# Two stacked MLP layers behind a gated attention on one Trainium2 core: the end of the first layer's output taken token group by token group

## The chip, the cores and the metric

The kernel runs on one core of one Trainium2 chip. The metric is the device time of one execution in microseconds (us). Its engines are named here as in the profile: PE is TensorE (PEld its weight loads), DVE is VectorE, ACT is ScalarE, POOL is GpSimd, SP is SyncE, which issues the transfers.

## The reference

Everything is float32. A gated linear attention with a running state gives 1536 rows of 320 numbers; two MLP layers follow.

```python
C = f_stab * C + i_stab * outer(v_t, k_t)          # per head, 8 heads of 40, over 768 steps, 2 batches
n = f_stab * n + i_stab * k_t
y_t = sigmoid(o_gate_t) * (C @ q_t) / max(|n @ q_t|, 1)
x = y.transpose(0, 2, 1, 3).reshape(1536, 320)
# layer 1: rms norm, then d_ff = 1536
xn = x / sqrt(mean(x * x) + 1e-6) * rms_g
x = (silu(xn @ w_gate) * (xn @ w_val)) @ w_out
# layer 2: d_ff = 2048
h = x @ w_in
out = (max(h, 0) + alpha * min(h, 0)) @ w_out2
```

## The kernel before

**Tiles.** The 1536 tokens are taken as four tiles (NT) of TW = 384, each of G = 3 groups of CH = 128. The first and the last tile are written out, the two between are two passes of one loop. In each tile two streams are woven together: the MLP of tile t, and the attention of tile t + 1. The last tile has no attention beside it.

**Precision.** Most matmuls of the MLP are fp32r ones. Each operand is split in a rounded part and what is left of it, and a product is made of three terms: high by high, high by low, low by high. A projection (`project`, lines 944 to 957) of one block of 128 hidden units is 8 matmuls with 384 moving columns, each with a weight load of its own; the five with the high part of the input come first, the three with the low part last. An output block (`accumulate`, lines 959 to 970) is 9 matmuls with 320 moving columns, three for each token group, into ACC[0], ACC[1] and ACC[2], three PSUM banks. Transposes and the attention's products of k and q, of p and v and of the state are plain float32.

**Layer 1** has J1 = 12 hidden blocks. Block j is `gate` j (8 matmuls into GV[0]), `val` j (8 into GV[1]) and `out1` j (9). For a block, ACT makes the tanh th1 of gate (line 516), DVE makes u (line 716) and, once val is there, hid (line 722); ACT rounds hid to the high part in hidT (line 494), POOL makes the low part (line 834), and the output block needs both.

**The crossing to layer 2.** The result of layer 1 lies in ACC as tokens by features and has to be the moving operand of layer 2. `x2` copies it to `tok`, a part of the array `shared` (ACT groups 0 and 2, lines 529 and 530; DVE group 1, lines 729 and 730). `x2T` transposes each group on PE (three transposes of 128 columns, line 1001) into GV[0], GV[1] and ACC[0], ACT rounds it to the high part of x2T (line 535), DVE makes the low part (line 734). Then `in` 0 can start; its low terms wait for all three groups.

**Layer 2** has J2 = 16 blocks. `in` j is 8 matmuls into GV[j % 2], `out2` j the 9 of the output. Its weights are streamed: per block ACT and DVE split a piece of `win` (lines 501 and 502; 708 and 709), ACT and POOL one of `w` (lines 510 and 826). DVE makes u and hid (lines 739 and 742). The splits of win for block j + 2 stand behind hid of block j on DVE. Those for blocks 0 and 1 stand behind val 11.

**The order** is the same list for all engines: `MLP` gives the MLP's steps, `ATT` the 40 of the attention, and `merged()` lays the attention's steps between them by the pairs in `MARKS` (so many attention steps done by such an MLP step). Each engine goes through the list and does its part of every step; semaphores tie them. Of the attention's steps of a group, `D0` and `D1` are decay masks (two matmuls of 512 columns each), `S` the products of k and q (16 matmul records, DVE makes pT from them, line 659), `state`, `inter` and `intra` what follows (`intra` is line 922), `norm` and `scale` the rms norm (xn, line 699).

```python
MLP = [("gate", 0), ("val", 0)]
for _j in range(1, J1):
    MLP += [("gate", _j), ("val", _j), ("out1", _j - 1)]
MLP += [("out1", J1 - 1), ("x2", 0), ("x2T", 0), ("in", 0), ("in", 1)]
for _j in range(2, J2):
    MLP += [("in", _j), ("out2", _j - 2)]
```

## Time and profile before

| what | value |
|---|---|
| median of the runs | 523.59 us (521.03, 523.59, 525.62) |
| the profiled execution's own time | 525.28 us |
| its span, first to last instruction | 523.5 us |
| PE, PEld, DVE busy | 494.2, 468.1, 359.5 us |
| ACT, POOL busy | 204.0, 233.3 us |

The span is what the trace shows; 1.8 us of the execution's own time lie around it. Busy times overlap: a PE matmul is counted until its modelled end, so the starts of the weight loads tell better when PE moved on.

### The profile page before, as it was taken

What the parts mean: (1) busy time and instruction counts of PE and PEld (TensorE: products, weight loads), DVE (VectorE), ACT (ScalarE), POOL (GpSimd) and SP (SyncE); (2) the same over time, 40 slices, a digit from 0 to 9 for tenths busy, and PEclk for the clock granted to TensorE, in tenths of its full rate; (3) what the DMA queues carried; (4) which work ended last, traced back from release to release, by engine and by line L of the source; (5) the groups of instructions that cost most, each with busy time, mean ns of one, the idle gap of its engine ahead of it and who ended that gap; (6) DMA issues with size and microseconds to landing.
All of it is one profiled execution on the core that took longest, in us unless ns stands there. A gap on an engine that the chain in (4) does not pass through costs nothing.

```text
span 523.5 us, 9899 instructions
## 1 busy us (share of the span) xinstructions
PE 494.2 (94%) x3113; PEld 468.1 (89%) x3113; DVE 359.5 (69%) x710; ACT 204.0 (39%) x508; POOL 233.3 (45%) x250
## 2 busy tenths in 40 slices
PE   5988889999999999999999999999999999998996
PEld 3877888998999999998998989998998999988995
DVE  7475598749989656438989656447989732248784
ACT  1331434444544323234553423233553422234452
POOL 3340357742755424331764524332664622225664
PEclk9565799999999999999999999999999999999999
DMA  7744642032442390002342392002333320004462
GB/s 121 174 86 56 154 152 92 3 86 55 111 109 84 101 159 19 1 1 57 97 119 68 91 164 45 0 0 52 78 111 90 86 64 2 0 4 101 120 139 95
DMA packets 80725, 41.14 MB, mean 79 GB/s; under 512 B 51548, under 2 KB 80684, under 8 KB 80684
## 3 DMA queue, kind: packets, MB, share of 16 engines
q1 hardware_dynamic: 80684, 40.65, 35.2%
q8 instruction: 19, 0.31, 0.3%
q14 instruction: 22, 0.18, 0.1%
HBM read 38.67 MB, written 1.97 MB: 78 GB/s over the span
## 4 chain that ended last, share of the span: by engine, by line
PE 40%; issue 25%; DVE 14%; POOL 11%; DMA 4%; ACT 2%; SPq 0%; POOLq 0%; DVEq 0%; ACTq 0%
PE bank L956 20%; PE bank L964 8%; POOL hidT L834 5%; POOL w L826 4%; PE bank L967 4%; PE bank L922 3%; DMA shared<-in_moe_w_in 2%; DVE win L709 2%; DVE u L739 2%; DMA shared<-in_moe_w_out 1%; POOL decay_rhs L801 1%; DVE hid L742 1%; PE bank L910 1%; PE bank L917 1%; PE bank L928 1%
## 5 line engine op out<-in xcount | busy, mean ns | idle before, releaser
L834 POOL TENSOR_TENSOR hidT<-hid,hidT 128x384 fp32r<-128x384 f32 x112 | 118.3, 1056 | 233.0 <-ACT hidT L494 232.1
L494 ACT CAST hidT<-hid 128x384 fp32r<-128x384 f32 x112 | 57.5, 513 | 142.8 <-DVE hid L722 91.8
L956 PE MATMUL bank<-x2T,win 128*128 128x384 f32 x512 | 100.5, 340 | 2.4 <-DVE win L709 1.6
L956 PEld LDWEIGHTS bank<-x2T,win 128*128 128x128 f32 x512 | 87.3, 188 | 4.7 <-DVE win L709 2.0
L716 DVE SCALAR_TENSOR_TENSOR u<-th,bank 128x384 f32<-128x384 f32 x48 | 26.6, 554 | 87.7 <-ACT th L516 84.8
L956 PE MATMUL bank<-xT,wg 128*128 128x384 f32 x384 | 76.6, 342 | 3.6 <-DVE u L716 2.8
L956 PE MATMUL bank<-xT,wv 128*128 128x384 f32 x384 | 76.0, 340 | 0.0
L964 PE MATMUL bank<-w,hidT 128*128 128x320 f32 x384 | 69.6, 316 | 5.1 <-POOL w L826 4.7
L956 PEld LDWEIGHTS bank<-xT,wg 128*128 128x128 f32 x384 | 66.8, 191 | 5.2 <-issue 3.1
L964 PEld LDWEIGHTS bank<-w,hidT 128*128 128x128 f32 x384 | 58.4, 188 | 12.1 <-POOL w L826 11.1
L956 PEld LDWEIGHTS bank<-xT,wv 128*128 128x128 f32 x384 | 67.0, 189 | 1.1 <-DVE hid L722 0.3
L826 POOL TENSOR_TENSOR w<-shared,w 128x320 fp32r<-128x320 f32 x60 | 54.7, 912 | 7.2 <-ACT w L510 7.2
L964 PE MATMUL bank<-wo,hidT 128*128 128x320 f32 x288 | 51.2, 313 | 0.0
L516 ACT ACTIVATE th<-bank 128x384 f32<-128x384 f32 x48 | 23.6, 491 | 59.5 <-PE bank L956 59.5
L739 DVE TENSOR_SCALAR u<-bank,alpha_sb 128x384 f32<-128x384 f32 x64 | 39.4, 616 | 10.2 <-PE bank L956 8.9
L964 PEld LDWEIGHTS bank<-wo,hidT 128*128 128x128 f32 x288 | 44.4, 188 | 1.1 <-ACT hidT L494 0.2
L708 DVE TENSOR_TENSOR win<-shared,win 128x256 fp32r<-128x256 f32 x64 | 38.1, 595 | 8.6 <-ACT win L502 8.1
L501 ACT CAST win<-shared 128x256 fp32r<-128x256 f32 x64 | 25.9, 404 | 42.7 <-DMA shared<-in_moe_w_in 22.0
L967 PE MATMUL bank<-w,hidT 128*128 128x320 f32 x192 | 38.5, 309 | 0.0
L742 DVE SCALAR_TENSOR_TENSOR hid<-bank,u 128x384 f32<-128x384 f32 x64 | 35.7, 558 | 2.2
L709 DVE TENSOR_TENSOR win<-shared,win 64x128 fp32r<-64x128 f32 x64 | 36.4, 568 | 0.9
L722 DVE SCALAR_TENSOR_TENSOR hid<-u,bank 128x384 f32<-128x384 f32 x48 | 26.5, 552 | 13.2 <-PE bank L956 11.1
(127 smaller groups left out, 679.3 us busy)
## 6 DMA issues: line engine op xcount, KB each, us to landing
shared<-in_moe_w_out SPq DMA_DIRECT2D x38, 320.0 KB, 5.4
shared<-in_moe_w_in SPq DMA_DIRECT2D x34, 256.0 KB
shared<-in_moe_w_in SPq DMA_DIRECT2D x34, 128.0 KB
q_in<-in_q SPq DMA_DIRECT2D x12, 160.0 KB, 4.4
k_in<-in_k SPq DMA_DIRECT2D x12, 160.0 KB, 4.7
v_in<-in_v SPq DMA_DIRECT2D x12, 160.0 KB, 4.7
o_in<-in_o_gate SPq DMA_DIRECT2D x12, 160.0 KB, 4.3
shared<-in_moe_w_gate SPq DMA_DIRECT2D x6, 256.0 KB
```

What stands on the lines that cost most here:

```text
L494: a.copy(hidT[:, i % NH, 0], hid[:, i % 2]).then_inc(s_hid_hi, 1)
L708: vec.tensor_tensor(win[:, p, NB:2 * NB], win_raw[:, pair, 0:NB, cols], win[:, p, 0:NB].bitcast(F32), ALU.subtract)
L709: vec.tensor_tensor(win[REM:P, p, 2 * NB], win_raw[REM:P, pair, NB, cols], win[REM:P, p, 2 * NB].bitcast(F32), ALU.subtract).then_inc(s_wi ...
L716: vec.scalar_tensor_tensor(u[:, :], th1[:, :], 1.0, GV[0][:, 0:TW], ALU.add, ALU.mult).then_inc(s_u, 1)
L722: vec.scalar_tensor_tensor(hid[:, p], u[:, :], 0.5, GV[1][:, 0:TW], ALU.mult, ALU.mult).then_inc(s_hid, 1)
L739: vec.tensor_scalar(u[:, :], GV[p][:, 0:TW], 0.0, alpha_sb[:, j:j + 1], ALU.min, ALU.mult).then_inc(s_leak, 1)
L742: vec.scalar_tensor_tensor(hid[:, p], GV[p][:, 0:TW], 0.0, u[:, :], ALU.max, ALU.add).then_inc(s_hid, 1)
L826: gp.tensor_tensor(w2[:, p, 1], w2_raw[:, pair, p], w2[:, p, 0].bitcast(F32), ALU.subtract).then_inc(s_w2_lo, 1)
L834: gp.tensor_tensor(hidT[:, i % NH, 1], hid[:, i % 2], hidT[:, i % NH, 0].bitcast(F32), ALU.subtract).then_inc(s_hid_lo, 1)
L956: last = te.matmul(dst, w[:, blk, col:col + P], x[:, part, xb, :], start=(n == 0), stop=(n == len(terms) - 1))
L964: te.matmul(ACC[g][:, 0:DM], hidT[:, i % NH, 0, g * CH:(g + 1) * CH], w, start=(first and m == 0), stop=False)
L967: last = te.matmul(ACC[g][:, 0:DM], hidT[:, i % NH, 1, g * CH:(g + 1) * CH], w_hi, start=False, stop=final)
```

## The change

Block numbers are counted from 0. One more gate and val pair stands ahead of the first output block, so that in the whole of layer 1 `out1` runs two blocks behind instead of one. `out1` 10 and 11 are gone; their 18 matmuls are now `tail` 0, 1 and 2, one for each token group, each with blocks 10 and 11 (six matmuls: high, high, low of block 10, then of block 11). ACC[g] is complete after `tail` g. The copies to `tok` follow each tail, the transposes are now three steps `x2T` 0, 1, 2 and go into ACC instead of GV. `in` 0 is taken in three steps of 128 columns (`in0` 0, 1, 2), `in` 1 in one of 128 and one of 256 (`in1` 0 and 1). For the other engines `in0` 2 and `in1` 1 are the old steps `in` 0 and `in` 1 (`DONE`). The first two splits of win move ahead: that of block 0 behind val 10, that of block 1 between gate 11 and val 11. MARKS is new: attention step S of group 1, which stood before `out1` 10, and state, inter and intra of group 1 come later in the list.

```diff
-MLP = [("gate", 0), ("val", 0)]
-for _j in range(1, J1):
-    MLP += [("gate", _j), ("val", _j), ("out1", _j - 1)]
-MLP += [("out1", J1 - 1), ("x2", 0), ("x2T", 0), ("in", 0), ("in", 1)]
+MLP = [("gate", 0), ("val", 0), ("gate", 1), ("val", 1)]
+for _j in range(2, J1):
+    MLP += [("gate", _j), ("val", _j), ("out1", _j - 2)]
+
+MLP += [("tail", 0), ("tail", 1), ("x2T", 0), ("tail", 2), ("x2T", 1), ("in0", 0), ("x2T", 2), ("in0", 1), ("in1", 0), ("in0", 2), ("in1", 1)]
+DONE = {("in0", 2): ("in", 0), ("in1", 1): ("in", 1)}
...
-MARKS = [(0, 0), (5, 0), (34, 22), (35, 23), (37, 24), (38, 25), (57, 37), (58, 37), (68, 38), (69, 40), (71, 40)]
+MARKS = [(0, 0), (5, 0), (33, 21), (44, 22), (45, 24), (62, 37), (63, 37), (73, 38), (74, 40), (76, 40)]
...
-        X2BANK = [GV[0], GV[1], ACC[0]]
+        X2BANK = ACC
...
                     dve.wait_ge(s_hid, BACK + JA * t + j)
                     vec.scalar_tensor_tensor(u[:, :], th1[:, :], 1.0, GV[0][:, 0:TW], ALU.add, ALU.mult).then_inc(s_u, 1)
+                    if j == J1 - 1:
+                        split_win(t, 1)
                 elif what == "val":
...
-                    if j == J1 - 1:
+                    if j == J1 - 2:
                         split_win(t, 0)
-                        split_win(t, 1)
...
-            def project(dst, w, x, col, first_of=None, t=None):
+            def project(dst, w, x, col, first_of=None, t=None, cols=slice(0, TW)):
...
-                            pe.wait_ge(s_x2_lo, G * t + G)
-                    last = te.matmul(dst, w[:, blk, col:col + P], x[:, part, xb, :], start=(n == 0), stop=(n == len(terms) - 1))
+                            pe.wait_ge(s_x2_lo, G * t + cols.stop // CH)
+                    last = te.matmul(dst, w[:, blk, col:col + P], x[:, part, xb, cols], start=(n == 0), stop=(n == len(terms) - 1))
...
+                elif what == "tail":
+
+                    g, at = j, slice(j * CH, (j + 1) * CH)
+                    for i in (J1 - 2, J1 - 1):
...
+                        pe.wait_ge(s_hid_hi, BACK + JA * t + i + 1)
+                        for m in range(2):
+                            te.matmul(ACC[g][:, 0:DM], hidT[:, i % NH, 0, at], wo[:, m, i, :], start=False, stop=False)
+                        pe.wait_ge(s_hid_lo, BACK + JA * t + i + 1)
+                        last = te.matmul(ACC[g][:, 0:DM], hidT[:, i % NH, 1, at], wo[:, 0, i, :], start=False, stop=(i == J1 - 1))
...
+                elif what in ("in0", "in1"):
+
+                    i = int(what[2])
+                    cols = slice(j * CH, TW if (what, j) == ("in1", 1) else (j + 1) * CH)
+                    pe.wait_ge(s_win_lo, J2 * t + i + 1)
+                    pe.wait_ge(s_x2_hi, G * t + cols.stop // CH)
+                    last = project(GV[i][:, cols], win[:, i], x2T, 0, "in", t, cols)
+                    if cols.stop == TW:
+                        last.then_inc(s_in_mm, 1)
```

ACT has the same two moves of split_win as DVE.

PE at the crossing of the first tile, before. L964 and L967 are output blocks, L910, L928, L917 and L922 the attention's S, state, inter and intra, L1001 the transposes, L956 projections (here `in` 0 to 2), L886 the attention's transposes of q.

```order
L910 MATMUL bank<-qT,kT 128x128 x8
L964 MATMUL bank<-wo,hidT 128x320 x6
L967 MATMUL bank<-wo,hidT 128x320 x3
L928 MATMUL bank<-v_in,kw 104x82 x4
L964 MATMUL bank<-wo,hidT 128x320 x6
L967 MATMUL bank<-wo,hidT 128x320 x3
L917 MATMUL bank<-C,qT 128x82 x4
L1001 MATMUL bank<-ident,shared 128x128 x9
L922 MATMUL bank<-v_in,pT 128x41 x8
L956 MATMUL bank<-x2T,win 128x384 x16
L886 MATMUL bank<-ident,q_in 104x128 x4
L956 MATMUL bank<-x2T,win 128x384 x8
```

The same place now, from the end of `tail` 1 on. L1010 and L1012 are the tails, L1020 the transposes, L960 projections, L914, L932 and L921 the attention's S, state and inter.

```order
L1012 MATMUL bank<-wo,hidT 128x320
L1020 MATMUL bank<-ident,shared 128x128 x3
L1010 MATMUL bank<-wo,hidT 128x320 x2
L1012 MATMUL bank<-wo,hidT 128x320
L1010 MATMUL bank<-wo,hidT 128x320 x2
L1012 MATMUL bank<-wo,hidT 128x320
L1020 MATMUL bank<-ident,shared 128x128 x3
L960 MATMUL bank<-x2T,win 128x128 x8
L1020 MATMUL bank<-ident,shared 128x128 x3
L960 MATMUL bank<-x2T,win 128x128 x24
L914 MATMUL bank<-qT,kT 128x128 x8
L960 MATMUL bank<-x2T,win 128x256 x8
```

The 16 wide matmuls are now 32 of 128 columns and 8 of 256; the attention's steps that stood among output blocks and transposes come behind them.

DVE at the end of layer 1 of the first tile, before (L716 u, L722 hid, L699 the norm's xn, L708 and L709 the splits of win; L659 is the attention's pT):

```order
L716 SCALAR_TENSOR_TENSOR u<-th,bank 128x384
L722 SCALAR_TENSOR_TENSOR hid<-u,bank 128x384
L708 TENSOR_TENSOR win<-shared,win 128x256
L709 TENSOR_TENSOR win<-shared,win 64x128
L708 TENSOR_TENSOR win<-shared,win 128x256
L709 TENSOR_TENSOR win<-shared,win 64x128
L659 TENSOR_TENSOR pT<-bank,dx 128x4x128 x2
```

The same place now (L719 u, L727 hid, L710 and L711 the splits, L701 xn, L733 the copy of group 1):

```order
L727 SCALAR_TENSOR_TENSOR hid<-u,bank 128x384
L710 TENSOR_TENSOR win<-shared,win 128x256
L711 TENSOR_TENSOR win<-shared,win 64x128
L719 SCALAR_TENSOR_TENSOR u<-th,bank 128x384
L710 TENSOR_TENSOR win<-shared,win 128x256
L711 TENSOR_TENSOR win<-shared,win 64x128
L701 SCALAR_TENSOR_TENSOR xn<-xa,stat,grow 128x320
L727 SCALAR_TENSOR_TENSOR hid<-u,bank 128x384
L733 COPY shared<-bank 128x320
```

A split of win and, where there is attention, xn stand between u and hid of block 11; nothing stands between hid and the copy.

## Rows read from the trace of the kernel before

**Rows 1.** The page: busy time by engine, and the granted clock in 40 slices.
```profile
PE 494.2 (94%) x3113; PEld 468.1 (89%) x3113; DVE 359.5 (69%) x710; ACT 204.0 (39%) x508; POOL 233.3 (45%) x250
...
PEclk9565799999999999999999999999999999999999
```

**Rows 2.** Timeline of tile 2's crossing (columns: start us, us, engine line, operation).
```profile
351.55 0.55 DVE L699 SCALAR_TENSOR_TENSOR xn<-xa,stat,grow 128x320 f32<-128x320 f32 x1
...
355.95 0.97 PEld L910 LDWEIGHTS bank<-qT,kT 40*128 40x128 f32 x16 [0.25 <-issue]
...
360.43 1.29 DVE L659 TENSOR_TENSOR pT<-bank,dx 128x512 f32<-128x512 f32 x2
...
361.18 0.97 PEld L917 LDWEIGHTS bank<-C,qT 104*128 104x128 f32 x8 [0.74 <-DVE pT L659]
...
362.71 0.64 PEld L1001 LDWEIGHTS bank<-ident,shared 128*128 128x128 f32 x6 [0.32 <-DVE shared L730]
...
363.32 1.86 PEld L922 LDWEIGHTS bank<-v_in,pT 128*128 128x128 f32 x16
...
365.10 2.74 PEld L956 LDWEIGHTS bank<-x2T,win 128*128 128x128 f32 x16
...
368.87 1.34 PEld L956 LDWEIGHTS bank<-x2T,win 128*128 128x128 f32 x8 [0.52 <-issue]
...
370.63 0.88 PEld L964 LDWEIGHTS bank<-w,hidT 128*128 128x128 f32 x6 [0.43 <-POOL w L826]
```

**Rows 3.** Timeline of the last tile's crossing, same columns.
```profile
464.29 1.40 PEld L956 LDWEIGHTS bank<-xT,wv 128*128 128x128 f32 x8
...
464.66 0.49 ACT L516 ACTIVATE th<-bank 128x384 f32<-128x384 f32 x1 [1.54 <-PE bank L956]
465.18 0.56 DVE L716 SCALAR_TENSOR_TENSOR u<-th,bank 128x384 f32<-128x384 f32 x1 [2.61 <-ACT th L516]
465.68 0.94 PEld L964 LDWEIGHTS bank<-wo,hidT 128*128 128x128 f32 x6
...
466.11 0.55 DVE L722 SCALAR_TENSOR_TENSOR hid<-u,bank 128x384 f32<-128x384 f32 x1 [0.37 <-PE bank L956]
466.58 0.48 PEld L967 LDWEIGHTS bank<-wo,hidT 128*128 128x128 f32 x3
...
467.28 1.02 POOL L834 TENSOR_TENSOR hidT<-hid,hidT 128x384 fp32r<-128x384 f32 x1 [3.07 <-ACT hidT L494]
...
467.62 0.40 ACT L501 CAST win<-shared 128x256 fp32r<-128x256 f32 x1
...
467.93 0.29 ACT L502 CAST win<-shared 128x128 fp32r<-128x128 f32 x1
468.36 0.45 PEld L967 LDWEIGHTS bank<-wo,hidT 128*128 128x128 f32 x3 [0.21 <-POOL hidT L834]
...
468.60 0.29 DVE L709 TENSOR_TENSOR win<-shared,win 64x128 fp32r<-64x128 f32 x1
...
468.92 0.43 DVE L708 TENSOR_TENSOR win<-shared,win 128x256 fp32r<-128x256 f32 x1
...
469.46 0.31 PEld L1001 LDWEIGHTS bank<-ident,shared 128*128 128x128 f32 x3 [0.66 <-ACT shared L530]
...
470.35 0.64 PEld L1001 LDWEIGHTS bank<-ident,shared 128*128 128x128 f32 x6 [0.58 <-DVE shared L730]
...
471.87 2.72 PEld L956 LDWEIGHTS bank<-x2T,win 128*128 128x128 f32 x16 [0.88 <-issue]
...
473.56 0.62 DVE L739 TENSOR_SCALAR u<-bank,alpha_sb 128x384 f32<-128x384 f32 x1 [1.09 <-PE bank L956]
...
475.46 1.34 PEld L956 LDWEIGHTS bank<-x2T,win 128*128 128x128 f32 x8 [0.87 <-DVE win L709]
```

**Rows 4.** Line 922, the shortest, median and longest matmul.
```profile
L922 PE MATMUL bank<-v_in,pT x192: 198/283/415, 20.6 to 394.9; 128*128 128x41 f32 x192
```

**Rows 5.** VectorE in 125.6 to 184 us (columns: stretch, us, busy).
```profile
125.60:184.00 58.40, 50.23 (x94) 1.00 0.37 97
```

More of the change, by code:

```diff
@@ L512, in mlp @@
             def mlp(what, j, t):
+                what, j = DONE.get((what, j), (what, j))
                 if what == "gate":
@@ L516, in mlp @@
                     a.activation(th1[:, :], GV[0][:, 0:TW], ACT.Tanh, scale=0.5).then_inc(s_th1, 1)
+                    if j == J1 - 1:
+                        split_win(t, 1)
                 elif what == "val":
                     round_hidden(t, j)
-                    if j == J1 - 1:
+                    if j == J1 - 2:
                         split_win(t, 0)
-                        split_win(t, 1)
-                elif what == "x2":
-                    act.wait_ge(s_y_out, 16 * t + 16)
-                    for g in (0, 2):
-                        if g:
-                            act.wait_ge(s_out_mm, BACK + JA * t + J1)
-                        else:
-                            act.wait_ge(s_acc_mm, 4 * t + 1)
-                        a.copy(tok[:, g, 0:DM], ACC[g][:, 0:DM]).then_inc(s_x2_act, 1)
-                        a.copy(tok[:, g, DM:DUP], ACC[g][:, DM - REM:DM]).then_inc(s_x2_act, 1)
+                elif what == "tail" and j != 1:
+                    if j:
+                        act.wait_ge(s_out_mm, BACK + JA * t + J1)
+                    else:
+                        act.wait_ge(s_y_out, 16 * t + 16)
+                        act.wait_ge(s_acc_mm, 4 * t + 1)
+                    a.copy(tok[:, j, 0:DM], ACC[j][:, 0:DM]).then_inc(s_x2_act, 1)
+                    a.copy(tok[:, j, DM:DUP], ACC[j][:, DM - REM:DM]).then_inc(s_x2_act, 1)
                 elif what == "x2T":
                     act.wait_ge(s_in_mm, BACK + J2 * t)
-                    for g in range(G):
-                        act.wait_ge(s_x2T_mm, BACK + G * t + g + 1)
-                        a.copy(x2T[:, 0, :, g * CH:(g + 1) * CH], tri(X2BANK[g])).then_inc(s_x2_hi, 1)
+                    act.wait_ge(s_x2T_mm, BACK + G * t + j + 1)
+                    a.copy(x2T[:, 0, :, j * CH:(j + 1) * CH], tri(X2BANK[j])).then_inc(s_x2_hi, 1)
                 elif what == "in":
@@ L711, in mlp @@
             def mlp(what, j, t):
+                what, j = DONE.get((what, j), (what, j))
                 if what == "gate":
@@ L722, in mlp @@
                     vec.scalar_tensor_tensor(hid[:, p], u[:, :], 0.5, GV[1][:, 0:TW], ALU.mult, ALU.mult).then_inc(s_hid, 1)
-                    if j == J1 - 1:
+                    if j == J1 - 2:
                         split_win(t, 0)
-                        split_win(t, 1)
-                elif what == "x2":
+                elif what == "tail" and j == 1:
                     dve.wait_ge(s_acc_mm, 4 * t + 2)
@@ L731, in mlp @@
                 elif what == "x2T":
-                    for g in range(G):
-                        dve.wait_ge(s_x2_hi, G * t + g + 1)
-                        vec.tensor_tensor(x2T[:, 1, :, g * CH:(g + 1) * CH], tri(X2BANK[g]), x2T[:, 0, :, g * CH:(g + 1) * CH].bitcast(F32), ALU.subtract).then_inc(s_x2_lo, 1)
+                    dve.wait_ge(s_x2_hi, G * t + j + 1)
+                    vec.tensor_tensor(x2T[:, 1, :, j * CH:(j + 1) * CH], tri(X2BANK[j]), x2T[:, 0, :, j * CH:(j + 1) * CH].bitcast(F32), ALU.subtract).then_inc(s_x2_lo, 1)
                 elif what == "in":
@@ L828, in mlp @@
             def mlp(what, j, t):
+                what, j = DONE.get((what, j), (what, j))
                 if what == "in" and j:
@@ L1003, in mlp @@
                 elif what == "in":
                     pe.wait_ge(s_win_lo, J2 * t + j + 1)
-                    if j == 0:
-                        pe.wait_ge(s_x2_hi, G * t + G)
-                        pe.wait_ge(s_x2_lo, G * t + 1)
-                    elif j >= 2:
-                        pe.wait_ge(s_hid, BACK + JA * t + J1 + j - 1)
-                    project(GV[j % 2][:, 0:TW], win[:, j % 2], x2T, 0, "in" if j == 0 else None, t).then_inc(s_in_mm, 1)
+                    pe.wait_ge(s_hid, BACK + JA * t + J1 + j - 1)
@@ L1011, in mlp @@
+                    project(GV[j % 2][:, 0:TW], win[:, j % 2], x2T, 0).then_inc(s_in_mm, 1)
                 elif what == "out2":
```

20 lines of the change are left out of this document (14 added, 6 removed).

## The prediction

> **What bounds the kernel now.** First the page's busy times and the clock [rows 1]: PE is busy 94% of the span, its weight loads 89%, and the granted clock is in its top tenth from the sixth of the 40 slices on (lower only in slices two to five, ahead of the first MLP tile). So PE sets the pace, and there are two ways to win: take work from PE, or close a hole in it. Holes are read in the timeline, at the idle time in brackets behind the weight loads. At a crossing to layer 2 beside attention [rows 2] they are 0.74 us (inter waits for pT), 0.32 (transposes wait for the copy of group 1), 0.52 (`in` 2 waits for its split of win) and 0.43 (the first `out2` waits for its weights): 2.0 us, at each of three such crossings. At the last crossing [rows 3] no attention fills in: 0.21, 0.66, 0.58 and 0.88 before `in` 0, then 0.87 before `in` 2. That is all the change can close: about 3 x 2.0 + 2.3 + 0.9 = 9 us of 525.
>
> **What it adds on PE.** The tails hold the same 18 matmuls, the transposes are the same nine, so the only new PE work is in `in` 0 and 1. Before: 16 weight loads with 384 moving columns from 365.10 to the 367.8 at which the loads after them begin, 2.72 us, 0.17 each [rows 2, 3]. Now: 32 matmuls of 128 columns and 8 of 256, each with its own full weight load. What a narrow fp32r matmul costs, no row shows; bounds from both sides:
> - Low: the attention's S, 128 moving columns, 16 records in 0.97 us [rows 2], 0.06 each. But its operands fill only 40 of the rows, in two halves by turns, so two can be at work together. The new ones fill all 128.
> - Near: a full 128 by 128 load with a short moving side. Line 922 has only 41 moving columns and still takes 1.86 us for 16, 0.11 each; the transposes, 128 columns, 0.64 us for 6, 0.10 to 0.11 [rows 2]. A load of this size seems to be the floor. I take 0.11.
> - High: line 922 is plain float32, and its 96 matmuls of the program stand as 192 records [rows 4], two per matmul: 0.22. If a narrow fp32r matmul ran like a plain float32 one, it would cost that.
>
> Wide ones give the slope: 320 columns take 0.155 (nine in 0.90 + 0.48 us, [rows 3]), 384 take 0.172, so 256 take 0.138 (estimate), and the same line at 128 gives 0.104, near the 0.11. Work added per tile: 32 x 0.11 + 8 x 0.138 - 2.72 = +1.9 us; 0.3 at the low end, 5.4 at the high end.
>
> Here the Trainium skill speaks against my floor. "TensorE: Matmul & The Clock Gate", section "Back-to-back issue gap", gives a sustained 81 ns per pair of load and matmul at 128 columns; the section "LDWEIGHTS (loading the stationary operand)" of the same page gives columns / 1.2, that is 107 ns for a load, whatever the rows. The trace's 0.11 [rows 2] agrees with the second; with 81 ns the sum below would be 3.7 us less (128 x 0.029), 527.0 in all.
>
> **What it adds as a wait.** `tail` 0 needs both parts of hid 11, and DVE now makes the split of win for block 1 between u and hid of block 11. I put the last tile together from rows 3, on the old clock. Gate 11 is issued by 464.29. ACT's tanh ends at 465.15, DVE's u at 465.74, ACT's split follows the tanh (0.40 + 0.29) to 465.85, DVE's split of 0.43 + 0.29 ends at 466.6, hid starts there instead of at 466.11. POOL's low part started 1.17 after hid's start and PE went on 1.08 after that: 468.9. PE: val 11 to 465.68, `out1` 9 takes 1.38, to 467.06, the first five matmuls of `tail` 0 take 0.78, to 467.84. So PE stands 1.06 us for the low part of block 11, where it stood 0.21 before; all of tail 1 and the transposes are queued behind it.
>
> From there: `tail` 0 done 469.05, `tail` 1 (6 x 0.155) 469.98, transposes 0.32, 470.3 (the copy is no later: before, 1.10 us lay between the release at 468.36 and the transposes at 469.46), `tail` 2 471.25, transposes 471.57, `in0` 0 (8 x 0.11) 472.45, transposes 472.77, then `in0` 1, `in1` 0, `in0` 2, 24 x 0.11, 475.41. DVE started on `in` 0 0.33 us after its last load (471.87 + 8 x 0.17 = 473.23, DVE at 473.56): now 475.74. The split for `in` 2 is behind that as before, and the weights of `out2` too. The last tile therefore loses 2.2 us, although its copies are overlapped: PE must now do tail 2, all narrow matmuls and a third of `in` 1 before `in` 0 is whole. With 0.06 it would still lose about 0.6, with 0.22 5.7.
>
> **Tiles 0 to 2.** Added work +1.9. Removed holes -2.0, if all go: inter no longer stands ahead of the transposes, S, state, inter and the rest of `in` 1 stand ahead of `in` 2 and cover the 1.9 us from `in` 0 to its split (473.56 to 475.46 in rows 3). New: the wait in `tail` 0, 1.1 (xn, 0.55, also stands before hid here; the two mask matmuls now behind val 11 give about as much back). Inter behind S waits for pT (1.29 for two), which queues behind u, hid and the split of `in` 0: 0.3, estimate. And S, state, inter move from a stretch where DVE has room to one where it is busy 50.2 of 58.4 us [rows 5]: 0.2. Sum +1.5 per tile, 4.5 for three.
>
> **Start of layer 1.** Gate 2 now follows val 1 with no output block between. Gate 1 to u takes until 465.74 in rows 3, a val until 465.68: about 0.1 of a wait at each start, 0.4 for four. The deeper lag helps nothing there, since in layer 1 PE doesn't wait for hidT except at its end (the 0.21).
>
> **Moved at nothing.** The tails' copies cost ACT and DVE what they did, and both are idle there. SP's reload of win is released by both splits of block 1, which come one to two us earlier; the next split needs it only two pairs later. `tok` and the ACC banks for the transposes add no wait: `out2` 0 is far behind them.
>
> Sum: 4.5 + 2.2 + 0.4 = +7.1 us. Against the profiled execution's 525.28 that is 532.4; the median of the runs is 1.69 lower, so I state 530.7, 1.4% slower. A measurement tells about 1%, 5.2 us, from no change.
>
> **The rivals.**
> - *A, as forecast*: 530.7, own range 527 to 534 (the wait in tails, pT and DVE's crowd each may be half or double). Chance 0.45.
> - *B, a narrow fp32r matmul runs in the passes of plain float32*: +0.11 on each of 128 of them, +14.1, 544.8. For it: two records per plain float32 matmul, and no row of fp32r under 320 columns. Against: one record each at 320 and 384 and a straight line through both. 0.27. "FP8 and Floating Point Precision", section "TensorE Precision Notes", gives true float32 four passes and the reduced form as one read cut to fewer bits, with nothing on width; by that B has no ground, and the trace agrees in that fp32r is one record, but at wide ones only.
> - *C, not slower: a load of 128 columns is hidden behind the matmul before it*, so that a narrow one costs 0.06 to 0.085. Place: the 32 of each tile. At 0.06 it gives back 6.4 us, 524.3; at 0.085, 3.2, 527.5. It decides from about 0.095 down, where the loss falls under 1%. For it: S. Against: line 922. 0.17, of which 0.04 lie over 1% faster (with the new wait covered as well).
> - *D, DVE becomes the bound in layer 2*: pT's 1.29 in each of three tiles falls on a DVE that is already 86% busy, +3.9, 534.6. Against: PE's holes there are for POOL's weights more than for DVE. 0.11.
>
> Faster by over 1%: 0.04. Within 1%: 0.13 of C and 0.15 of A, 0.28. Slower by over 1%: 0.30 of A, B and D, 0.68. The range reaches to C's low end and B, 524 to 546.
>
> **What would show it.** The records of 128 columns of `in`: spacing 0.11 (A), 0.22 (B), under 0.095 (C). A weight load in `tail` 0 that waits about 1 us for POOL's hidT in every tile. From val 11's first load to DVE's u of `in` 0 in the last tile: 9.27 us before, 11.4 now. Holes of 0.74, 0.52 and 0.43 gone in tiles 0 to 2; if POOL's or DVE's waits further on in layer 2 grow by over 1 us per tile, D. The forecast is wrong if the crossing in tiles 0 to 2 takes less PE time than before, or if hid 11 isn't late.

## The result and the profile after

The changed kernel takes 536.13 us in the median (four runs, 534.31 to 537.6) against 522.31 (four, 520.33 to 525.62): ratio 1.0256, interval 1.019 to 1.0323. It is slower, as forecast, by 13.8 us where 7.1 was forecast; the forecast time was 530.7, the range 524 to 546. Two losses that the prediction did not have account for most of the rest. A median here takes all runs of a kernel, a ratio with its interval leaves out the slow ones, over 1.5% above the fastest, so the two can differ by some tenths of a per cent.

The page, against [rows 1]: busy PE is only 3.5 us more, the span 12.3 us more (535.8). PE's clock shows a new dip in the middle, slice 24, and the instruction queue q8 moved 29 packets where the page of before has 19.

```profile
PE 497.7 (93%) x3209; PEld 474.3 (89%) x3209; DVE 352.9 (66%) x710; ACT 204.0 (38%) x508; POOL 230.0 (43%) x250
...
PEclk9955999999999999999999979999999999999999
...
q8 instruction: 29, 0.48, 0.4%
```

The two traces are best cut where PE loads its first weights of gate 0 of a tile. All profiled executions of this study stand in the table; "start" is everything ahead of tile 0's gate 0, which no edit but the paddings of e9 to e11 touches (the same 207 weight loads in all fourteen traces).

| us of the profiled execution | start | tile 0 | tile 1 | tile 2 | tile 3 | span |
|---|---|---|---|---|---|---|
| before | 55.4 | 124.0 | 119.3 | 120.5 | 104.3 | 523.5 |
| after | 51.3 | 132.1 | 124.1 | 123.8 | 104.4 | 535.8 |
| e1 splits back | 48.0 | 127.7 | 123.8 | 122.0 | 103.7 | 525.2 |
| e2 before, splits ahead | 50.8 | 123.3 | 118.4 | 119.3 | 103.8 | 515.6 |
| e3 before, narrow | 52.3 | 126.1 | 123.5 | 121.9 | 107.1 | 531.0 |
| e4 wide | 55.7 | 132.4 | 120.3 | 121.3 | 104.3 | 534.0 |
| e5 before, lag two | 50.8 | 125.1 | 118.6 | 119.9 | 103.7 | 518.1 |
| e6 before, narrow outside the loop | 51.7 | 125.8 | 122.4 | 120.7 | 105.9 | 526.5 |
| e7 late lag | 51.0 | 126.1 | 123.9 | 122.4 | 104.9 | 528.3 |
| e8 wide, splits back | 52.0 | 126.8 | 119.6 | 120.8 | 103.6 | 522.8 |
| e9 before, 48 waits | 52.3 | 124.7 | 122.3 | 119.4 | 104.9 | 523.5 |
| e10 narrow, 160 waits | 64.9 | 125.8 | 120.6 | 121.6 | 104.7 | 537.6 |
| e11 splits back, 170 waits | 64.3 | 127.1 | 120.7 | 121.8 | 104.7 | 538.5 |
| e12 the best try | 47.9 | 124.6 | 118.4 | 119.5 | 102.6 | 513.1 |

So after loses 8.1, 4.8, 3.3 and 0.2 us in the four tiles, 16.4 in all (worked out before rounding), and its span is only 12.3 more because its start happened to be 4.0 us shorter. The start differs from one execution to the next by as much (last section), so the tiles tell more than a single span does. Still, each tile is read from one trace, and the clock enters there too. The lower clock of the start reaches into tile 0 by different amounts: from the first load of gate 0 to that of gate 1 it is 4.2 us in before, 4.1 in after and 5.0 in e1, e8 and e12, on the same work. And e9's tile 3 is 0.7 us longer than that of before with the same computing instructions, with some 3.4 us at the lower clock in it. Differences under 1 us between two tiles are therefore only indications.

**The last crossing**, the answer to [rows 3], timeline of after (columns: start us, us, engine line, operation):

```profile
476.12 0.56 DVE L719 SCALAR_TENSOR_TENSOR u<-th,bank 128x384 f32<-128x384 f32 x1 [0.38 <-ACT th L519]
...
477.05 0.29 DVE L711 TENSOR_TENSOR win<-shared,win 64x128 fp32r<-64x128 f32 x1
477.37 0.55 DVE L727 SCALAR_TENSOR_TENSOR hid<-u,bank 128x384 f32<-128x384 f32 x1
...
478.55 1.00 POOL L838 TENSOR_TENSOR hidT<-hid,hidT 128x384 fp32r<-128x384 f32 x1 [3.40 <-ACT hidT L496]
...
479.60 0.19 PEld L1012 LDWEIGHTS bank<-wo,hidT 128*128 128x128 f32 x1 [0.78 <-POOL hidT L838]
...
480.70 0.32 PEld L1020 LDWEIGHTS bank<-ident,shared 128*128 128x128 f32 x3
...
483.39 3.69 PEld L960 LDWEIGHTS bank<-x2T,win 128*128 128x128 f32 x32
...
486.33 0.62 DVE L742 TENSOR_SCALAR u<-bank,alpha_sb 128x384 f32<-128x384 f32 x1 [1.51 <-PE bank L960]
...
488.23 1.34 PEld L960 LDWEIGHTS bank<-x2T,win 128*128 128x128 f32 x8 [1.15 <-DVE win L711]
```

Here the forecast's steps stand one by one. DVE splits win (ending 477.34) between u and hid, POOL is late by that, and PE waits 0.78 us for the low part (in tiles 1 and 2 also 0.21 for the high part, just before). The 32 narrow loads take 3.69 us: (3.69 - 0.19) / 31 = 0.113 each, where 0.11 was taken. From val 11's first load at 475.23 to DVE's u of `in` 0 it is 11.10 us; before it was 9.27, the forecast was 11.4. Yet the tile as a whole lost only 0.2 us, see below.

**The crossing of tile 1**, the answer to [rows 2]:

```profile
249.04 1.01 PEld L960 LDWEIGHTS bank<-x2T,win 128*128 128x128 f32 x8
249.98 0.83 PEld L932 LDWEIGHTS bank<-v_in,kw 128*104 128x104 f32 x8
250.77 0.97 PEld L921 LDWEIGHTS bank<-C,qT 104*128 104x128 f32 x8
251.66 1.34 PEld L960 LDWEIGHTS bank<-x2T,win 128*128 128x128 f32 x8
252.99 0.94 PEld L968 LDWEIGHTS bank<-w,hidT 128*128 128x128 f32 x6
```

`in` 1's last eight loads, 256 columns, begin at 249.04, and the next load follows 0.94 later: 0.118 each. Inter at 250.77 no longer waits, nor do `in` 2 at 251.66 and the first `out2` at 252.99: the holes of 0.74, 0.52 and 0.43 of [rows 2] are gone, as the prediction had it.

**The first loss that was not forecast, tile 0.** The timeline of ACT, DVE and PE, and SP's issues of the first piece of win:

```profile
113.69 0.41 ACT L503 CAST win<-shared 128x256 fp32r<-128x256 f32 x1 [4.06 <-DMA shared<-in_moe_w_in]
...
114.69 0.48 ACT L519 ACTIVATE th<-bank 128x384 f32<-128x384 f32 x1
...
115.20 0.56 DVE L719 SCALAR_TENSOR_TENSOR u<-th,bank 128x384 f32<-128x384 f32 x1
...
116.92 0.55 DVE L727 SCALAR_TENSOR_TENSOR hid<-u,bank 128x384 f32<-128x384 f32 x1
...
118.06 0.30 PEld L1010 LDWEIGHTS bank<-wo,hidT 128*128 128x128 f32 x2 [3.82 <-ACT hidT L496]
...
119.31 0.60 PEld L1010 LDWEIGHTS bank<-wo,hidT 128*128 128x128 f32 x2
```

```profile
106.66 0.37 SPq L383 DMA_DIRECT2D shared<-in_moe_w_in  x1
107.08 0.53 SPq L384 DMA_DIRECT2D shared<-in_moe_w_in  x1
```

ACT's split of win for block 0, now behind val 10, waits 4.06 us for a transfer whose two halves were issued at 106.66 and 107.08. The tanh of gate 11 is queued behind it, so u, hid and hidT of block 11 come about 4 us late, and PE stands 3.82 us in `tail` 0. Its clock falls on top: from 119.1 on it is granted at its lower level for 3.4 us, and the loads of the tails stand some 0.27 us apart in place of 0.155.

**The second, between the loop's two passes.** PE's weight loads:

```profile
304.11 0.48 PEld L971 LDWEIGHTS bank<-w,hidT 128*128 128x128 f32 x3
307.55 2.42 PEld L960 LDWEIGHTS bank<-xT,wg 128*128 128x128 f32 x8 [2.95 <-issue]
309.96 2.57 PEld L960 LDWEIGHTS bank<-xT,wv 128*128 128x128 f32 x8
...
314.46 1.40 PEld L960 LDWEIGHTS bank<-xT,wv 128*128 128x128 f32 x8
```

After the last output block of tile 1 PE stands 2.95 us and nothing in the profile holds it ("issue"); then 8 loads take 2.42 us and 2.57 in place of 1.4: the clock is granted at its lower level for 6.8 us, from 306.9 on. In the trace of before PE goes straight on at this place, and only its gate 1 waits later, 1.38 us for DVE:

```profile
298.70 1.37 PEld L956 LDWEIGHTS bank<-xT,wg 128*128 128x128 f32 x8
...
302.84 1.34 PEld L956 LDWEIGHTS bank<-xT,wg 128*128 128x128 f32 x8 [1.38 <-DVE u L716]
```

### The profile page after: what moved, and what is told of

Same layout as the page of the kernel before. It is cut to its first block, busy times and chain, and to the rows that moved or that the text cites. A ratio compares the mean times of both kernels' runs of the same rounds, so it can differ in the third digit from the quotient of the medians.

```text
span 535.8 us, 10109 instructions
## 1 busy us (share of the span) xinstructions
PE 497.7 (93%) x3209; PEld 474.3 (89%) x3209; DVE 352.9 (66%) x710; ACT 204.0 (38%) x508; POOL 230.0 (43%) x250
## 4 chain that ended last, share of the span: by engine, by line
issue 35%; PE 23%; POOL 17%; DVE 13%; DMA 5%; ACT 3%; SPq 0%; POOLq 0%; DVEq 0%; ACTq 0%
PE bank L960 11%; POOL hidT L838 7%; POOL w L829 5%; DMA shared<-in_moe_w_in 4%; PE bank L968 4%; POOL decay_rhs L804 3%; DVE win L711 2%; DVE u L742 2%; PE bank L971 2%; PE bank L926 2%; DVE hid L745 1%; DMA shared<-in_moe_w_out 1%; PE bank L914 1%; PE bank L921 1%; PE bank L932 1%
## 5 line engine op out<-in xcount | busy, mean ns | idle before, releaser
L838 POOL TENSOR_TENSOR hidT<-hid,hidT 128x384 fp32r<-128x384 f32 x112 | 116.3, 1038 | 243.0 <-ACT hidT L496 241.8
L960 PE MATMUL bank<-x2T,win 128*128 128x384 f32 (+2 forms) x608 | 109.1, 324 | 1.9 <-DVE win L711 1.9
L960 PEld LDWEIGHTS bank<-x2T,win 128*128 128x128 f32 x608 | 95.1, 189 | 3.3 <-DVE win L711 2.4
L960 PE MATMUL bank<-xT,wg 128*128 128x384 f32 x384 | 78.9, 349 | 6.7 <-issue 2.7
L719 DVE SCALAR_TENSOR_TENSOR u<-th,bank 128x384 f32<-128x384 f32 x48 | 26.6, 554 | 85.6 <-ACT th L519 85.2
L960 PE MATMUL bank<-xT,wv 128*128 128x384 f32 x384 | 76.4, 342 | 0.7 <-DVE hid L727 0.7
L960 PEld LDWEIGHTS bank<-xT,wg 128*128 128x128 f32 x384 | 68.4, 195 | 9.7 <-issue 6.9
L960 PEld LDWEIGHTS bank<-xT,wv 128*128 128x128 f32 x384 | 68.3, 192 | 1.2 <-DVE hid L727 1.0
L968 PEld LDWEIGHTS bank<-w,hidT 128*128 128x128 f32 x384 | 58.4, 188 | 12.4 <-POOL w L829 10.9
L710 DVE TENSOR_TENSOR win<-shared,win 128x256 fp32r<-128x256 f32 x64 | 38.7, 605 | 14.4 <-ACT win L504 14.1
L742 DVE TENSOR_SCALAR u<-bank,alpha_sb 128x384 f32<-128x384 f32 x64 | 39.3, 615 | 11.4 <-PE bank L960 10.2
L968 PE MATMUL bank<-wo,hidT 128*128 128x320 f32 x240 | 42.6, 312 | 0.0
L968 PEld LDWEIGHTS bank<-wo,hidT 128*128 128x128 f32 x240 | 37.0, 188 | 0.8
L711 DVE TENSOR_TENSOR win<-shared,win 64x128 fp32r<-64x128 f32 x64 | 34.7, 542 | 0.9
L727 DVE SCALAR_TENSOR_TENSOR hid<-u,bank 128x384 f32<-128x384 f32 x48 | 26.6, 554 | 12.6 <-PE bank L960 11.0
```

What stands on the lines that cost most here:

```text
L710: vec.tensor_tensor(win[:, p, NB:2 * NB], win_raw[:, pair, 0:NB, cols], win[:, p, 0:NB].bitcast(F32), ALU.subtract)
L711: vec.tensor_tensor(win[REM:P, p, 2 * NB], win_raw[REM:P, pair, NB, cols], win[REM:P, p, 2 * NB].bitcast(F32), ALU.subtract).then_inc(s_wi ...
L719: vec.scalar_tensor_tensor(u[:, :], th1[:, :], 1.0, GV[0][:, 0:TW], ALU.add, ALU.mult).then_inc(s_u, 1)
L727: vec.scalar_tensor_tensor(hid[:, p], u[:, :], 0.5, GV[1][:, 0:TW], ALU.mult, ALU.mult).then_inc(s_hid, 1)
L742: vec.tensor_scalar(u[:, :], GV[p][:, 0:TW], 0.0, alpha_sb[:, j:j + 1], ALU.min, ALU.mult).then_inc(s_leak, 1)
L838: gp.tensor_tensor(hidT[:, i % NH, 1], hid[:, i % 2], hidT[:, i % NH, 0].bitcast(F32), ALU.subtract).then_inc(s_hid_lo, 1)
```

## The experiments

**e1: the moved splits back.**

```diff
-                    if j == J1 - 1:          # gate, ACT and DVE
-                        split_win(t, 1)
...
-                    if j == J1 - 2:          # val
+                    if j == J1 - 1:
                         split_win(t, 0)
+                        split_win(t, 1)
```

> The changed kernel with both splits of win for blocks 0 and 1 back behind val 11, on ACT and DVE; nothing else. Theory (the moved split costs most): in tile 0 ACT stood 4.06 us for the load of win with the tanh of gate 11 queued behind, PE 3.8 us at tail 0 and then at half clock for some 3 us. That goes: tail 0 of tile 0 waits under 0.5 us, its matmuls keep 0.15 us spacing, and the wait for the low part in the later tiles falls from 0.78 to 0.2 to 0.5. Sum -4 to -7 us against the changed kernel, about 530. Rival (narrow matmuls and order cost it): under 2 us, 534 to 536.

528.93 us, ratio to before 1.0127 (1.0084 to 1.017), 7.2 under after. ACT's timeline in tile 0:

```profile
108.73 0.49 ACT L519 ACTIVATE th<-bank 128x384 f32<-128x384 f32 x1 [0.79 <-PE bank L958]
...
111.19 0.40 ACT L503 CAST win<-shared 128x256 fp32r<-128x256 f32 x1
```

The tanh of gate 11 no longer stands behind a wait, the split comes 2.5 us later and finds its data. No load of the tails waits over 0.1 us in tile 0, one waits 0.26 us in tiles 1 and 2 and 0.55 in tile 3. Tile 0 went from 132.1 to 127.7, tiles 1 to 3 gained 0.3, 1.8 and 0.7. The stop at the second pass is still there, but the clock is low behind it for 3.4 us instead of 6.8, which is worth tile 2's 1.8 (half of 3.4 is 1.7):

```profile
299.49 2.42 PEld L958 LDWEIGHTS bank<-xT,wg 128*128 128x128 f32 x8 [3.05 <-issue]
```

The theory holds for tile 0, at 4.4 us; 3.3 us of the 10.6 between the two profiled spans are the start (51.3 against 48.0).

**e2: the same two moves on the kernel before.** The edit is e1's, the other way round, made to the kernel before.

> The kernel before with only the two splits of win moved ahead (block 0 behind val 10, block 1 between gate 11 and val 11). Theory: the same wait for the load appears in tile 0, with hid 11 late by 3 to 4 us, here seen at out1 11; out1 10 stands ahead of it, so PE loses 2.5 to 4 us there and possibly clock: +4 to +6 us, 527 to 529. Rival (the wait exists only because the new order reaches gate 11 earlier): +1 us or less.

518.0 us (four runs), 0.9899 (0.9817 to 0.9981). The theory fell. The rival's number is met, but not its reason, since the new order reaches this split later and not earlier (109.6 us, 108.48 here). The moved splits make the old kernel faster, by 0.5 to 1.2 us in each tile. PE at tile 2's crossing shows why, beside [rows 2]:

```profile
353.63 0.48 PEld L969 LDWEIGHTS bank<-wo,hidT 128*128 128x128 f32 x3
354.07 1.01 PEld L919 LDWEIGHTS bank<-C,qT 104*128 104x128 f32 x8
354.96 1.02 PEld L1003 LDWEIGHTS bank<-ident,shared 128*128 128x128 f32 x9
355.95 1.87 PEld L924 LDWEIGHTS bank<-v_in,pT 128*128 128x128 f32 x16
```

The 0.74 us hole ahead of inter and the 0.32 ahead of the second transposes are gone: the waits were for DVE's pT and its copy of group 1, which the two splits no longer stand ahead of. And in tile 0 there is no wait for the load: SP issues it at 101.93 and the split stands at 108.48. So a split behind val 10 is harmless by itself. What differs is when the load is issued. It needs the last piece of w_out split on POOL (line 851 here, 100.02 to 101.83; in after line 853, 104.98 to 106.56). That piece's place is a fixed index in the list MLP (26), which was gate 9 and is val 9 in the new list: POOL now has the low part of hid 9 ahead of it. e7 tests this.

**e3: narrow matmuls alone, on the kernel before.**

```diff
-                    project(GV[j % 2][:, 0:TW], win[:, j % 2], x2T, 0, "in" if j == 0 else None, t).then_inc(s_in_mm, 1)
+                    pieces = {0: ((0, 1), (1, 2), (2, 3)), 1: ((0, 1), (1, 3))}.get(j, ((0, 3),))
+                    for a, b in pieces:
+                        cols = slice(a * CH, b * CH)
+                        last = project(GV[j % 2][:, cols], win[:, j % 2], x2T, 0, "in" if j == 0 else None, t, cols)
+                    last.then_inc(s_in_mm, 1)
```

> The kernel before with only in 0 and in 1 cut into 128-column (four) and 256-column (one) pieces at their old place. Theory A: spacing 0.11 per narrow matmul, +1.9 us of PE in each tile, partly covered by nothing, so +6 to +8 us, 529 to 531, if it is all on the path. Rival: the wait for in 2's split and the wait for w's low part (0.5 + 0.4 in tiles 0 to 2) shrink by what in 1 takes longer, so +3 to +5. For the stop at the loop's second pass (PE stood 2.95 us in the changed kernel for nothing that the profile shows, then ran at half clock): if longer PE code in the loop is its cause, it appears here too, since this adds the same 24 matmuls; if not, PE goes from tile 1 to tile 2 as before.

532.88 us (532.80 to 533.08), 1.0189 (1.0122 to 1.0257). Larger than theory A's sum, and the stop of 2.90 us at the second pass is there. The 40 loads take 4.58 us in tile 0, against 2.72: +1.86. e10 takes the stop away. Tile 3 has a loss of its own in this trace: the clock is at its lower level for 10.2 us from 476.9 on, and `in` 0 to 2 take 10.58 us. The same stretch in e10, which has the same computing instructions:

```profile
476.50 10.58 PEld L956 LDWEIGHTS bank<-x2T,win 128*128 128x128 f32 x48 [0.88 <-issue]
```

```profile
485.54 4.68 PEld L958 LDWEIGHTS bank<-x2T,win 128*128 128x128 f32 x40 [0.88 <-issue]
...
490.48 1.34 PEld L958 LDWEIGHTS bank<-x2T,win 128*128 128x128 f32 x8 [0.26 <-DVE win L709]
```

What made the clock fall there in e3 and not in e10 or e6 stays open.

**e4: after without narrow matmuls.**

```diff
-MLP += [("tail", 0), ("tail", 1), ("x2T", 0), ("tail", 2), ("x2T", 1), ("in0", 0), ("x2T", 2), ("in0", 1), ("in1", 0), ("in0", 2), ("in1", 1)]
+MLP += [("tail", 0), ("tail", 1), ("x2T", 0), ("tail", 2), ("x2T", 1), ("x2T", 2), ("in", 0), ("in", 1)]
-MARKS = [(0, 0), (5, 0), (33, 21), (44, 22), (45, 24), (62, 37), (63, 37), (73, 38), (74, 40), (76, 40)]
+MARKS = [(0, 0), (5, 0), (33, 21), (41, 22), (42, 24), (59, 37), (60, 37), (70, 38), (71, 40), (73, 40)]
```

> The changed kernel with in 0 and in 1 at full width again, both behind the third group's transposes; tails, transposes by group and moved splits stay. Theory A: -1.9 us per tile of PE, but in the last tile PE now waits for the third group's copy, rounding and low part (1.5 to 2 us), and in tiles 0 to 2 as well since no attention stands there: net -2 to +1 us, 533 to 537. Rival (narrow ones cost what they hold): -7 us, 529. If the stop at the loop's second pass comes from PE code length, it is gone here, -5 us more.

534.42 us, 1.0193 (1.0114 to 1.0271), within the expected 533 to 537 and 1.7 under after's median, which four runs of each can't tell from nothing. No stop at the second pass and 19 packets; tiles 1 and 2 fall to 120.3 and 121.3, but tile 0 keeps its wait (3.96 us). PE now waits 0.54 us ahead of the last transposes and 0.87 to 0.92 ahead of `in` 0, where the narrow pieces left no wait.

**e5: the lag alone, on the kernel before.**

```diff
-MLP = [("gate", 0), ("val", 0)]
-for _j in range(1, J1):
-    MLP += [("gate", _j), ("val", _j), ("out1", _j - 1)]
-MLP += [("out1", J1 - 1), ("x2", 0), ("x2T", 0), ("in", 0), ("in", 1)]
+MLP = [("gate", 0), ("val", 0), ("gate", 1), ("val", 1)]
+for _j in range(2, J1):
+    MLP += [("gate", _j), ("val", _j), ("out1", _j - 2)]
+MLP += [("out1", J1 - 2), ("out1", J1 - 1), ("x2", 0), ("x2T", 0), ("in", 0), ("in", 1)]
```

> The kernel before with only the output blocks of layer 1 two blocks behind; its last two still whole, its x2, transposes and in as before. Theory: gate 2 of tile 0 is reached one output block earlier and waits for its weights (1.3 us for ACT's wg in the changed kernel), and the later weight pieces and rows of the attention stall gate or val more, so tile 0's layer 1 is 2 to 3 us longer; in tiles 1 to 3 about 0.2 us each at the start, and out1 10 no more waits for anything. Sum +2 to +4, 524 to 526. Rival: nothing, 522 to 523, and then tile 0's loss in the changed kernel is all the wait for win's load.

520.47 us (ten runs), 0.9966 (0.9923 to 1.0008): no difference that can be told. The theory's +2 to +4 fell in its sum, and the time is under the rival's 522 to 523 too. By tile it is mixed: tile 0 +1.1, with the wait of 1.30 us for ACT's wg that was expected (gate 2 reaches its weights too early), tiles 1 to 3 -0.7, -0.7, -0.6. The rival's second half, that tile 0's loss in the changed kernel is then all the wait for the load, does not follow: after has the wait of 1.30 us as well.

**e6: e3 in the first and the last tile only.**

```diff
-                    pieces = {0: ((0, 1), (1, 2), (2, 3)), 1: ((0, 1), (1, 3))}.get(j, ((0, 3),))
+                    pieces = {0: ((0, 1), (1, 2), (2, 3)), 1: ((0, 1), (1, 3))}.get(j if isinstance(t, int) else 2, ((0, 3),))
```

> As e3, but cut into narrow pieces only in the first and the last tile, which are written out; the loop's PE code is that of the kernel before. Theory (the stop of 2.9 us on PE at the loop's second pass comes from the length of the loop's PE code): no stop there, instruction transfers back to 19 packets from 29, clock full after it; tile 0 keeps its +1.5 and tile 3 its +2.9, tiles 1 and 2 are as before: 526 to 528. Rival (the stop comes from timing, since narrow matmuls run there): it depends on nothing here and could appear with tiles 1 and 2 wide as well.

529.04 us, 1.0132 (1.0033 to 1.0232). The theory as stated fell: the loop's PE code is that of the kernel before, and PE still stopped 2.98 us at the second pass, with 29 packets. What e3 and e6 share, and e4, e5 and before lack, is 24 more matmuls in tile 0, ahead of the loop. So the place of the loop's code came into question, and e9 was made for it.

**e7: the second block of lag only at the end of layer 1.** In after:

```diff
-MLP = [("gate", 0), ("val", 0), ("gate", 1), ("val", 1)]
-for _j in range(2, J1):
-    MLP += [("gate", _j), ("val", _j), ("out1", _j - 2)]
+MLP = [("gate", 0), ("val", 0)]
+for _j in range(1, J1 - 2):
+    MLP += [("gate", _j), ("val", _j), ("out1", _j - 1)]
+MLP += [("gate", J1 - 2), ("val", J1 - 2), ("gate", J1 - 1), ("val", J1 - 1), ("out1", J1 - 3)]
```

> The changed kernel with the output blocks of layer 1 one behind up to out1 8, and the second block of lag only at the end (gate 10, val 10, gate 11, val 11, out1 9, then the tails). Theory: tile 0's weights and gates meet as before, and val 10 comes later in tile 0 by an output block, so the wait for win's load shrinks from 4 to about 1 to 3 us; the stop at the loop's second pass stays. 530 to 533. Rival (the wait for the load is set by something that shifts with it): 535 to 537.

531.14 us, 1.0155 (1.0042 to 1.0267), as the theory had it. ACT in tile 0:

```profile
108.85 0.41 ACT L504 CAST win<-shared 128x256 fp32r<-128x256 f32 x1 [0.36 <-DMA shared<-in_moe_w_in]
...
109.85 0.48 ACT L520 ACTIVATE th<-bank 128x384 f32<-128x384 f32 x1
```

Index 26 of the list is gate 9 again, the load goes out at 101.93 as in e2, and the split waits 0.36 us instead of 4.06 although it stands where after has it. Tile 0 took 126.1 us, 6.0 less: 3.1 of it are PE's waits in `tail` 0 (0.73 and 0.78 instead of 3.82 and 0.78), 1.3 the wait for wg that the late lag avoids, and the clock no longer falls behind the tail's wait. Val 10 also comes an output block later here, but ACT reaches the split at 108.5, earlier than in after, so it is the load's earlier issue that took the wait away. That shows the chain: list index, POOL's last piece, the load's issue, ACT's split, the tanh behind it.

**e8: e4 and e1 together.** The edits are theirs.

> The changed kernel without narrow matmuls (as e4) and with the splits of win back behind val 11 (as e1): only lag, tails, transposes by group into ACC and the new places of the attention's steps are left. Theory: no wait for the load, no stop at the loop: e4 less the 5 to 7 us that e1 gained, 527 to 529; what is left over the kernel before is then tile 0's layer 1 and the bare wait for the third group. Rival (the parts do not add): outside 526 to 530.

522.42 us (ten runs), 1.0023 (0.9986 to 1.006), no different from before and outside the 526 to 530 of the theory: by the medians the parts do not add. By tile they do. From gate 0 of tile 0 on, taking the splits back is worth 7.3 us from after to e1 and 7.5 from e4 to e8; of the 11.2 us between the profiled spans of e4 and e8 the other 3.7 are the start (55.7 against 52.0). Lag, tails, transposes by group and the new places of the attention's steps together are worth nothing that can be measured. PE at tile 1's crossing, ahead of `in` 0:

```profile
240.28 1.33 PEld L958 LDWEIGHTS bank<-x2T,win 128*128 128x128 f32 x8 [0.87 <-issue]
```

This wait of 0.87 is what the narrow pieces cover.

**e9: 48 met waits at PE's start, on the kernel before.**

```diff
+            for _ in range(96):
+                pe.wait_ge(s_kT_mm, 1)
             pe.wait_ge(s_const, N_CONST)
```

(Two waits are built into one instruction; s_kT_mm is at 3 from the start.)

> The kernel before with 48 waits that are already met put at PE's very start, where PE waits 5 us for constants; no other instruction differs. In the built program the loop's PE code then begins 48 instructions later, as with the narrow matmuls of tile 0, and its last instruction falls into a further piece of 256 instructions (16 KB, the size of one instruction transfer: 0.31 MB in 19). Theory (the loop's PE code is kept between passes only if it touches seven such pieces, and is fetched again if it touches eight): the stop of about 3 us at the second pass appears here, 29 transfers instead of 19, a slow clock after it: +4 to +6 us, 526 to 528. Rival (the stop comes from narrow matmuls or their timing): none, 521 to 523.

523.09 us (ten runs), 1.002 (0.9981 to 1.006), and PE's loads at the second pass, with the page's line on q8:

```profile
299.24 1.34 PEld L958 LDWEIGHTS bank<-xT,wg 128*128 128x128 f32 x8 [2.86 <-issue]
300.56 1.40 PEld L958 LDWEIGHTS bank<-xT,wv 128*128 128x128 f32 x8
```

```profile
q8 instruction: 28, 0.46, 0.4%
```

The stop is there, and no computing instruction of this kernel differs from the one before. The instruction transfers went from 19 to 28. In the loop's second pass alone (299.2 to 418.6 us) the queue moved 8 packets, where before has none from 298.7 to 419.2:

```profile
q8 instruction: 8, 0.13, 0.5%
```

That settles the stop's cause as the place of the code, not narrow matmuls. Its price here is under what was expected, and the total fell into the rival's range: tile 1 is 3.0 us longer, tile 2 1.1 shorter, since PE's wait of 1.38 for DVE shrinks to 0.28 behind the stop and the clock did not drop. Behind the stop the clock was at its lower level for 6.8 us in after, for 3.4 in e1, e3, e6 and e7, and not at all in e9.

The built programs give the place. Counted from 0, PE's code in the loop of before runs from instruction 2103 to 3796 of its stream, pieces 8 to 14 in units of 256. In e9 and e6 it ends at 3844, in e3 at 3892, in after, e1 and e7 at 3899: piece 15. With seven pieces touched the second pass had no stop in six kernels (before, e2, e4, e5, e8, and e12 below), with eight it had one in six (after, e1, e3, e6, e7, e9).

**e10 and e11: padded back to seven pieces.** e9's edit with `range(320)` on e3, and with `range(340)` on e1.

> e3 with 160 such met waits at PE's start, so that the longer loop code again touches seven pieces (9 to 15). Theory: no stop at the second pass, 19 to 21 transfers; against e3 -4 to -6 us, so 527 to 529, less what the waits cost at the start (up to 3 us). What is left over the kernel before is the narrow matmuls alone, 1.3 to 1.9 us per tile. Rival: the stop stays, 532 to 535.

> The changed kernel with the splits of win back behind val 11 (e1) and 170 met waits at PE's start, so that the loop's PE code touches seven pieces. Theory: e1's 528.9 less 5, 523 to 525: both unexpected losses are gone and the change itself is left, within 1% of the kernel before. Rival: still 528 or more.

539.75 and 541.62 us, so both totals missed widely: the waits are dear, PE's first matmul starts at 20.01 us in e10 (5.38 in before),

```profile
20.01 4.69 PEld L867 LDWEIGHTS bank<-maskR,identR 128*128 128x128 f32 x12 [20.01 <-issue]
```

and the start is 12.6 us longer than e3's. Behind it, the theory holds. e11's loads where the loop begins again:

```profile
311.62 0.48 PEld L971 LDWEIGHTS bank<-w,hidT 128*128 128x128 f32 x3
312.06 1.37 PEld L960 LDWEIGHTS bank<-xT,wg 128*128 128x128 f32 x8
...
316.18 1.34 PEld L960 LDWEIGHTS bank<-xT,wg 128*128 128x128 f32 x8 [1.36 <-DVE u L718]
```

No stop, the clock stays, 20 packets in both, none of them in the second pass of e10. The loop touches pieces 9 to 15 (instructions 2311 to 4052 and 2325 to 4069). The padding waits themselves are not what makes the stop: e9 has 48 and stops, these have 160 and 170 and do not. Against their unpadded twins tile 1 fell by 2.9 (e3 to e10) and 3.1 us (e1 to e11). From gate 0 of tile 0 on, e10 is 4.6 us over before (472.7 against 468.1: 1.8, 1.3, 1.1, 0.4): the price of narrow matmuls alone. e11 is 6.1 over (474.3): 3.1, 1.4, 1.3, 0.4. Tile 0's 3.1 is about e5's 1.1 (the lag) and e10's 1.8 (the narrow pieces). Beside e8, which differs by the narrow pieces and the padding, e11 is 3.4 over: 0.3, 1.1, 1.0 and 1.1. In tiles 1 and 2 that is the 1.87 us of added loads less the 0.87 of waiting ahead of `in` 0 (tile 0 has more of the lower clock in e8).

**e12: a version that may beat both.** e2 with e7's list, and `("out1", J1 - 2), ("out1", J1 - 1)` in place of the tails.

> A version that may beat both: the kernel before with the two splits of win ahead (e2) and the second block of lag only at the end of layer 1 (as in e7); output blocks whole, transposes and in as before, loop code in place as before. e2's 518.0 and up to 0.7 us per tile that e5 gained in tiles 1 to 3: 515 to 518. If the wait for win's load in tile 0 comes back with gate 11 earlier by an output block: 519 to 521.

518.62 us (twelve runs, 514.47 to 522.14), 0.9967 (0.993 to 1.0003): 2.5 us under the median of before taken as for the ratio (521.12), not clear by the interval. e2 at 518.0 has an interval wholly below 1, with four runs. Either beats the changed kernel by some 17 us. By tile the two are level, 3.3 us (e2) and 3.0 (e12) under before from gate 0 of tile 0 on, so no gain of the late lag shows, and the expected 515 to 518 was just missed. There is no wait for win's load in tile 0.

## Why the prediction was right, and where it was off

- *The total*: 536.13 lies in the stated range of 524 to 546, but above theory A's own 527 to 534. The range holds it only because it reached up to rival B, and B's mechanism did not occur. So the direction and the price of the narrow loads were understood, and that the total fell inside is luck: of the 16.4 us that the four tiles lost, 9.3 come from losses that no theory had.
- *PE is the bound and the narrow loads cost 0.11*: right. 0.113 measured, 0.118 for 256 columns (0.138 taken), +1.87 us of loads per tile (32 x 0.114 + 0.94 - 2.72) for +1.9. Rival B, 0.22 each, did not occur, although the total came out more than a third of the way to it; C, under 0.095, did not either. The line from 384 and 320 columns down is not straight: 0.170, 0.155, 0.118 at 256 and 0.113 at 128, so the floor of a full load holds at 256 columns already. The Trainium skill's 81 ns ("TensorE: Matmul & The Clock Gate", "Back-to-back issue gap") doesn't fit the measured 113 ns; the 107 ns for a load of the same page ("LDWEIGHTS (loading the stationary operand)") is near it.
- *The wait in tail 0*: right, 0.78 in the last tile and 0.99 (0.78 + 0.21) in tiles 1 and 2, for 1.06.
- *Tiles 0 to 2, +1.5 each, and 0.1 at the start*: right once the two losses are taken out. e11, which has neither, lost 1.4 and 1.3 in tiles 1 and 2, though 3.1 in tile 0. There the 0.1 at the start was wrong: gate 2 comes an output block earlier and waits 1.30 us for ACT's part of its weights (e5 +1.1). And in tiles 1 and 2 the sum is partly luck: with the splits back its tail wait is smaller, 0.26 us in tiles 1 and 2 and 0.55 in tile 3, so the moved split had cost some 0.7 of that wait in tiles 1 and 2 and 0.2 in tile 3, and other terms made up for it: pT's 0.3 for inter was 0, and some 0.2 of "DVE's crowd" was more, seen as waits of 1.3 us for POOL's w early in layer 2 (18 such waits, 10.9 us in all, were 20 with 11.1 before; it is where they stand that changed).
- *The last tile, +2.2*: wrong in its sum, 0.2 measured. The step "gate 11 is issued by 464.29, on the old clock" failed: with `out1` two blocks behind, one output block (1.38 us) fewer stands ahead of gate 11, and PE gets there 1.2 us earlier (gate 0 to val 11's first load: 43.9 us, 45.1 before). From there to DVE's u of `in` 0 it was right within 0.4 (1.8 more, for 2.2). Less the 1.2 gained ahead, 0.6 is left, of which 0.4 came back later in layer 2, where among others the last wait for POOL's w fell from 1.86 to 0.76. The block was counted behind val 11 and not taken off ahead of it.
- *"SP's reload", "Moved at nothing"*: wrong. The prediction looked at the reload that the moved split releases, not at the first load that it waits for, and did not ask what is queued behind a DMA wait on ACT. 4.4 us in tile 0 (after to e1; 5.6 from e4 to e8). In tile 0 the first load of win comes behind the staging of the last piece of w_out, and that was not followed.
- *Not in the prediction at all*: the code's place. 3.1 us in tile 1 (e1 to e11). In tile 2 the lower clock behind the stop costs more, but the stop also covers the wait of 1.4 us for DVE: the two cancel in e1 (+0.2 over e11), and after, with 3.4 us more of the lower clock, pays 1.8 more.
- *The sum*: 7.1 forecast, e11's 6.1 without the two; 6.1 + 4.4 + 3.1 + 1.8 = 15.4 of the 16.4 behind the start. The rest is about what e1 gained in tiles 1 and 3 by its splits, 0.3 and 0.7.

## What to carry to other kernels

Overlap by group on a full TensorE is paid in weight loads: cutting a moving side of 384 into 128s kept the load's 0.113 us, so a third of the work cost two thirds of the time. Four crossings paid 7.5 us of added loads here, and the overlap gave back about half of it (e8 to e11: 3.4 us net). A step moved ahead that waits for a transfer must be followed in the one tile where the transfer is late, with all that stands behind it on its engine; in this kernel an order list whose other entries are given by index moved them too. And where an unrolled tile stands ahead of a loop, look for an "issue" stop at the loop's second pass and count the instruction packets in that pass before blaming the edit. Of the change's parts only the moved splits paid by themselves, on the old order (e2); on the new order, with its later load, they cost 7 us (after against e1).
